# Reordering the attention units of a fused attention and two-layer feed-forward kernel

## The diff under test

The order inside a TensorE unit becomes first values, scores, second values, turning; values and outputs lag by one unit more. The sums of four are split by output column half: three matmuls on the lower 64 columns, one on the upper. The adding of the first squares goes from VectorE to POOL. The unit numbers of the side work change: the first two units' weights earlier, all six token sums in unit 27, the whole root and the diagonal in unit 28, the halves of the sums of four in neighbouring units. After the last unit, products, turning and values are interleaved in another order, VectorE makes the last softmax sums before the first addition, and POOL divides by them before its input parts.

```diff
--- before.py
+++ after.py
@@ -47,7 +47,7 @@
 Q_PARTS = (0, 128, 356, 576)
 V_PARTS = (1, 3, NL)
 
-LAG_T, LAG_V, LAG_O = 3, 4, 5
+LAG_T, LAG_V, LAG_O = 3, 5, 6
 SRING = 4
 DRING = 4
 
@@ -85,15 +85,15 @@
 NPIECE1, NPIECE2 = 3 * J1, 2 * J2
 
 
-COMBINE_AT = ((13, 13, 14, 14), (22, 22, 23, 24))
-HIGH_AT = ((14, 14, 15, 15, 16, 16, 16), (23, 23, 24, 24, 25, 25, 25))
-POOL_LOW_AT = ((15, 15, 16, 16, 17), (25, 26, 26, 27, 28))
-DVE_LOW_AT = ((16, 17), (27, 28))
-SQUARES_AT = (17, 19, 22, 24)
-SUM_SQ_AT = (20, 23, 25)
-SUMS_AT = (26, 26, 26, 27, 27, 27)
-ROOT_AT = (28, 28, 28, 28, 28, 28, 29, 29, 29, 29, 29, 29)
-DIAG_AT = 29
+COMBINE_AT = ((11, 11, 12, 12), (16, 16, 17, 17))
+HIGH_AT = ((12, 12, 13, 13, 14, 14, 14), (17, 17, 18, 18, 19, 19, 19))
+POOL_LOW_AT = ((13, 13, 14, 14, 15), (18, 18, 19, 19, 20))
+DVE_LOW_AT = ((14, 15), (19, 20))
+SQUARES_AT = (16, 17, 23, 25)
+SUM_SQ_AT = (18, 24, 26)
+SUMS_AT = (27, 27, 27, 27, 27, 27)
+ROOT_AT = (28, 28, 28, 28, 28, 28, 28, 28, 28, 28, 28, 28)
+DIAG_AT = 28
 SPREAD_AT = (30, 32)
 NORM_AT = (31, 31, 31, 31, 32, 32, 32, 32)
 
@@ -105,9 +105,9 @@
 
 
 SUM_FOUR_AT = ((2, 3, 4, 5), (1, 2, 4, 5), (1, 2, 4, 5), (1, 2, 4, 5))
-POOL_V_AT = ((4, 6), (14, 16), (20, 22), (23, 25))
-KEEP_V_AT = ((5, 7), (15, 17), (21, 23), (24, 26))
-ADD_DOWN_AT = (2, 3, 4, 5)
+POOL_V_AT = ((5, 6), (14, 15), (20, 21), (23, 24))
+KEEP_V_AT = ((6, 7), (15, 16), (21, 22), (24, 25))
+ADD_DOWN_AT = (3, 4, 5, 6)
 
 BIASED = ((3,), (), (), (3,))
 
@@ -161,8 +161,8 @@
         vwin[0] = sb("vwin0", [128, NL, 2, GC], stack=att)
         sb("pad0", [128, 3504], stack=att)
         vd = [sb("vd0", [HK, 2, 2, GC], stack=att), None]
-        fours = sb("fours", [128, 2 * FPAD + HK - FSTEP // 2], stack=att)
-        sb("pad1", [128, 2780], stack=att)
+        fours = sb("fours", [128, 5 * FSTEP], stack=att)
+        sb("pad1", [128, 2779], stack=att)
         qs[1] = sb("qs1", [128, NH, SW], stack=att)
         kp[1] = sb("kp1", [128, NH, SW], stack=att)
         qd = sb("qd", [128, NH, SDP], stack=att)
@@ -638,6 +638,12 @@
                 x, y = (part(0, 1, 1), part(0, 0, 1)) if n == 2 else (part(0, 1, 0), xcomb[:, 1])
                 nc.gpsimd.tensor_tensor(xcomb[:, n], x, y, ALU.subtract).then_inc(xp_done, 1)
 
+            def first_sum(k):
+
+                pool.wait_ge(sq_done, k + 2)
+                ready(pool, ss_add, k)
+                nc.gpsimd.tensor_tensor(ssq[:, :], ssq[:, :], (tmp, nrm, tmp)[k][:, :], ALU.add).then_inc(ss_add, 1)
+
             for g in range(G_ALL):
                 b, i = group_of(g), g % NU
                 if g > 0:
@@ -654,13 +660,16 @@
                     for n, p in enumerate(POOL_LOW):
                         if POOL_LOW_AT[w][n] == g:
                             weights_low(w, p)
+                if g in SUM_SQ_AT:
+                    first_sum(SUM_SQ_AT.index(g))
+
             def x_low(p):
                 pool.wait_ge(xh_done, p + 1)
                 nc.gpsimd.tensor_tensor(xs[:, p, 1], x_source(0, p), xs[:, p, 0].bitcast(fp32),
                                         ALU.subtract).then_inc(xlp_done, 1)
 
+            normalise(G_ALL - 1)
             x_low(5)
-            normalise(G_ALL - 1)
             x_low(6)
             for u in range(1, NUF - 1):
                 for n in range(4):
@@ -828,8 +837,9 @@
                 nc.scalar.activation(sig[:, h], gt[:, h], ACT.Silu).then_inc(sig_done, 1)
 
 
+            keep_output(G_ALL - 6)
+            take_turned(G_ALL - 3)
             keep_output(G_ALL - 5)
-            take_turned(G_ALL - 3)
             first_copy(0)
             keep_output(G_ALL - 4)
             take_turned(G_ALL - 2)
@@ -1149,8 +1159,6 @@
                     for n, p in enumerate(DVE_LOW):
                         if DVE_LOW_AT[w][n] == g:
                             weights_low(w, p)
-                if g in SUM_SQ_AT:
-                    sum_squares(0, SUM_SQ_AT.index(g))
                 for n in range(12):
                     if ROOT_AT[n] == g:
                         first_root(n)
@@ -1201,8 +1209,8 @@
 
 
             x_low(0, 4)
+            sums(G_ALL - 1)
             add(0, 1)
-            sums(G_ALL - 1)
             for p in range(3, NP):
                 add(0, p)
             gated(0)
@@ -1440,10 +1448,12 @@
                 else:
                     pe.wait_ge(v_in[b], 16 * v_loads(0, NL))
                 ready(pe, vd_done, 2 * b + kt)
-                for u in range(2 * kt, 2 * kt + 3):
-                    c = FPAD + HK * kt - FSTEP * u
-                    last = mm(VF[0:HK, :], fours[:, c:c + HK], vwin[b % 2][:, u].rearrange("p x c -> p (x c)"),
-                              start=(u == 2 * kt), stop=(u == 2 * kt + 2))
+                for rows, k, units in ((halves[0], HK * kt, range(2 * kt, 2 * kt + 3)),
+                                       (halves[1], HK * kt + 64, range(2 * kt + 2, 2 * kt + 3))):
+                    for u in units:
+                        c = FPAD + k - FSTEP * u
+                        last = mm(VF[rows, :], fours[:, c:c + 64], vwin[b % 2][:, u].rearrange("p x c -> p (x c)"),
+                                  start=(u == units[0]), stop=(u == units[-1]), skip_group_check=True)
                 last.then_inc(vf_done, 1)
 
             def local_values(g, j):
@@ -1579,16 +1589,16 @@
 
             pe.wait_ge(consts, NCONST)
             for g in range(G_ALL):
-                qk(g)
                 old = g - LAG_V
                 if old >= 0 and local(old):
                     local_values(old, 0)
-                if g >= LAG_T:
-                    transposes(g - LAG_T)
+                qk(g)
                 if old >= 0 and local(old):
                     local_values(old, 1)
                 if old >= 0 and not local(old):
                     down_values(old)
+                if g >= LAG_T:
+                    transposes(g - LAG_T)
                 for v in range(NG):
                     if g in POOL_V_AT[v]:
                         fours_of_values(v, POOL_V_AT[v].index(g))
@@ -1598,16 +1608,18 @@
                 if g in SPREAD_AT:
                     spread(SPREAD_AT.index(g))
 
+            local_values(G_ALL - 5, 0)
             transposes(G_ALL - 3)
+            local_values(G_ALL - 5, 1)
+            product(0, 0)
             down_values(G_ALL - 4)
-            product(0, 0)
             transposes(G_ALL - 2)
+            product(0, 1)
             down_values(G_ALL - 3)
-            product(0, 1)
             product(0, 2)
             transposes(G_ALL - 1)
+            product(0, 3)
             down_values(G_ALL - 2)
-            product(0, 3)
             product(0, 4)
             down_values(G_ALL - 1)
             product(0, 5)
```

## The computation

```python
def _attn_ref(q, k, v):                      # factor = 4, Sd = S // 4
    q_d = q.reshape(B, H, Sd, factor, D).mean(axis=3)   # k_d, v_d alike
    out_d = sm_attn(q_d, k_d, v_d)           # softmax attention on 144 rows
    out_up = np.repeat(out_d, factor, axis=2)
    mask = np.abs(pos[:, None] - pos[None, :]) < factor
    ...                                      # masked softmax attention, all rows
    return out_up + out_local
...
x = attn_out.transpose(0, 2, 1, 3).reshape(B * S, H * D)      # 2304 x 512
rms = np.sqrt(np.mean(x * x, axis=-1, keepdims=True) + 1e-06)
xn = x / rms * rms_g
g = xn @ w_gate                                               # 512 x 1536
y = (silu(g) * (xn @ w_val)) @ w_out
r = np.maximum(y @ w_in, 0.0)                                 # 512 x 2048
return (r * r) @ w_out2
```

## Where the time went without the edit

| | before |
|---|---|
| time, median of 3 runs | 963.8 us (961.8 to 964.84) |
| profiled execution | 961.46 us, span 959.7 us |
| TensorE matmul busy | 926.0 us, 96% |
| VectorE / ScalarE / POOL busy | 66% / 45% / 60% |
| granted TensorE clock, mean | 0.991 |
| first product of the gated layer starts | 141.7 us into the span |

### One profiled run, no edit

The page is one execution under the profiler, slowest core; times in us unless marked ns, Lnnn a source line. Parts: engine busy times, 40 slices in busy tenths (PEclk is TensorE's granted clock), DMA queues, the critical chain, the costliest instruction groups (busy, mean ns, idle before and its releaser), DMA issues.

```text
span 959.7 us, 17641 instructions
## 1 busy us (share of the span) xinstructions
PE 926.0 (96%) x6136; PEld 829.7 (86%) x6136; DVE 636.5 (66%) x915; ACT 427.8 (45%) x1043; POOL 578.9 (60%) x620
## 2 busy tenths in 40 slices
PE   6999778999999999999999999999999999999998
PEld 5765667999989999999999998989898998989896
DVE  6677794678986668975555776667765456745353
ACT  3675475644465544465444464424342324423221
POOL 3376467787877867877667775555554445453520
PEclk9999879999999999999999999999999999999999
DMA  9741011322111111111111112121112101030101
GB/s 275 208 142 36 2 40 35 93 67 66 56 44 45 45 44 46 45 45 44 48 53 56 55 57 88 45 88 51 38 41 92 45 23 45 22 110 23 45 1 67
DMA packets 54288, 59.27 MB, mean 62 GB/s; under 512 B 5640, under 2 KB 46008, under 8 KB 54200
## 3 DMA queue, kind: packets, MB, share of 16 engines
q1 hardware_dynamic: 52616, 56.96, 19.2%
q10 hardware_dynamic: 1584, 1.18, 0.5%
HBM read 53.40 MB, written 4.72 MB: 61 GB/s over the span
## 4 chain that ended last, share of the span: by engine, by line
PE 77%; DVE 3%; issue 1%; ACT 1%; POOL 0%; DMA 0%; ACTq 0%; DVEq 0%
PE bank L1517 42%; PE bank L1572 20%; PE bank L1547 14%; DVE xs L1126 1%; DVE prod L1200 0%; ACT wst L750 0%; POOL wst L629 0%; DVE vt L1194 0%; ACT xs L784 0%; PE bank L1527 0%; DVE wst L1133 0%; DMA out_dram<-xT 0%; DVE gt L1194 0%; DVE wo L1239 0%; ACT xT L865 0%
## 5 line engine op out<-in xcount | busy, mean ns | idle before, releaser
L1517 PE MATMUL bank<-xs,wst 128*128 128x384 f32 x2520 | 503.3, 339 | 6.0 <-DVE vt L1194 2.2
L1517 PEld LDWEIGHTS bank<-xs,wst 128*128 128x128 f32 x2520 | 440.9, 188 | 30.9 <-issue 9.3
L629 POOL TENSOR_TENSOR wst<-wraw,wst 128x256 fp32r<-128x256 f32 x240 | 229.9, 976 | 134.7 <-ACT wst L750 133.0
L1572 PE MATMUL bank<-wo,gs 128*128 128x512 f32 x864 | 218.4, 393 | 1.4 <-ACT xT L865 0.8
L1547 PE MATMUL bank<-hb,wo 128*128 128x512 f32 x864 | 189.0, 336 | 1.3 <-DVE hb L1212 1.3
L1572 PEld LDWEIGHTS bank<-wo,gs 128*128 128x128 f32 x864 | 160.4, 188 | 29.8 <-DVE gs L1233 1.1
L1547 PEld LDWEIGHTS bank<-hb,wo 128*128 128x128 f32 x864 | 146.0, 188 | 9.9 <-issue 1.6
L1194 DVE TENSOR_TENSOR vt<-u,bank 128x384 f32<-128x384 f32 x120 | 66.2, 552 | 125.0 <-PE bank L1517 124.7
L750 ACT CAST wst<-wraw 128x256 fp32r<-128x256 f32 x360 | 123.1, 406 | 3.2 <-DMA wraw<-w_dram 2.5
L612 POOL TENSOR_TENSOR wraw<-wraw,stage 128x256 f32<-128x256 f32 x60 | 50.4, 841 | 101.4 <-DMA wraw<-w_dram 101.4
L828 ACT ACTIVATE sig<-gt 128x384 f32<-128x384 f32 x72 | 37.9, 526 | 125.5 <-DVE gt L1194 124.4
(11 more groups left out here) (113 smaller groups left out, 996.9 us busy)
## 6 DMA issues: line engine op xcount, KB each, us to landing
wraw<-w_dram SPq DMA_DIRECT2D x180, 128.0 KB, 2.3
stage<-w_dram SPq DMA_DIRECT2D x60, 128.0 KB, 2.1
woraw<-w_dram SPq DMA_DIRECT2D x28, 256.0 KB, 2.9
out_dram<-xT SPq DMA_DIRECT2D x18, 256.0 KB, 3.0
vwin<-v_dram SPq DMA_DIRECT2D x32, 128.0 KB, 8.0
kp<-k_dram SPq DMA_DIRECT2D x3, 1152.0 KB, 8.5
qs<-q_dram SPq DMA_DIRECT2D x3, 1152.0 KB, 11.8
kp<-k_dram SPq DMA_DIRECT2D x2, 448.0 KB, 7.4
```

The source lines that it names most:

```text
L629: nc.gpsimd.tensor_tensor(b[:, 1, :], w_source(w, p), b[:, 0, :].bitcast(fp32), ALU.subtract).then_inc(wlp_done, 1)
L1517: last = mm(XY[s % 2][:, 0:HC], wst[:, u % 2, p, pw, 128 * k:128 * k + 128], xs[:, p, px, k, :], start=(p not in CONTINUES and i == 0 and ...
L1572: last = mm(ACC[t][:, :], gs[:, v % 2, m, px, 128 * t:128 * t + 128], wo[:, 2 * j + m, pw, :], start=(j == 0 and n < 18 and i == 0), stop= ...
```

## A guess before measuring

TensorE was taken to run without a break mid attention stage, so only later waits could be won. Terms -4.5 - 1.5 + 1.5 + 0.5 = -4.0, with 1.5 us more -5.5, gave 958.3 us, range 953.5 to 963.

## Timing with the edit

Run time stayed within half a per cent, up by 0.27%.

The changed kernel takes 965.21 us (median of 20 runs, 963.03 to 967.89) where the kernel before, on the same chip, takes 962.6 us (20 runs, 959.98 to 964.84). The ratio is 1.0027, with a 95% interval of 1.0018 to 1.0036: slower by 2.6 us. The profiled execution took 967.1 us.

A forecast was written before the change was run, and what follows sets the result against it.

The forecast's parts named there:

- Root, diagonal and weights: Near the end of the attention stage: diagonal ready near 110.5 us, when TensorE arrives, taking back 4.5 of 5.4 us waited.
- The last softmax sums before the first addition: Before the first gate products: the sums no longer stand behind an addition that came at 147.2 us, gaining about 1.5 us.
- TensorE and VectorE no longer stopping each other: In units 31 to 35: the two engines no longer stop each other, gaining some 1.5 us more.
- The fourth 512-wide matmul in a call of sums of four: In each call of sums of four: overlaps the other column half, costing nothing to 0.2 us a call, 0.5 in all.
- the strongest way to a slower kernel: Fourth matmul does not overlap, 7.4 us, and waits for copies grow by 4: near 968 us; slower given 0.09.
- The halves of the sums of four in neighbouring units: In the attention stage: second half waits for VectorE's copy in the same unit; waits of 2.3 us may grow by 1.5.
- The order values, scores, values, turning: Inside a TensorE unit of the attention stage: later turning and another order of values and scores cost zero.

## Review

### Why the prediction was wrong

The prediction was a gain of 5.5 us, from 963.8 to 958.3 us; measured was a loss of 2.6 us, from 962.6 to 965.2 us (0.27%). The main cause: two parts of the change that it priced at +1.5 us and at zero, the sums of four in neighbouring units and the new order inside a TensorE unit, together cost 6.9 us, more than the 4.3 us that the rest of the change gains. With both put back and the rest kept, the kernel took 958.5 us, 0.9955 of the time before; with both in it takes 1.0027 of it, and the difference of 0.0072 is 6.9 us. Of the 8.1 us between forecast and outcome, 5.4 lie in these two parts, and 2.7 in the rest, which was to gain 7.0 us and gained 4.3.

Where time is lost inside the attention stage is told below by the start of VectorE's maxima, which come once in every unit, in one execution of each kernel.

- Root, diagonal and weights, forecast at -4.5 us: right. TensorE's wait for the diagonal fell from 5.4 to 0.3 us, and between units 27 and 31 the changed kernel won 4.2 us on the kernel before. With the two harmful parts put back it won 3.7 us, and VectorE made the diagonal at 110.4 us, where 110.5 was forecast.
- The last softmax sums before the first addition, forecast at -1.5 us: not seen. With the two harmful parts put back, the kernel is 3.8 us ahead at unit 35, and its products behind the last turning start 3.8 us earlier (149.6 instead of 153.4 us), so nothing is won between. (Of these 3.8 us, 2.0 reach the end of that execution, 957.7 against 959.7 us.) From TensorE and VectorE no longer stopping each other another -1.5 us was forecast; 0.6 us is seen, between units 31 and 35, with and without the harmful parts.
- The fourth 512-wide matmul in a call of sums of four, forecast at nearly nothing, with its full price as the strongest way to a slower kernel: the forecast was right. At whole clock a call takes 2.76 to 2.80 us with three matmuls or with four. The Trainium skill (TensorEngine Tiling (Array Packing), Key Properties) says that different tiles can load weights and multiply in parallel; the 2.76 us agree. The time came out on the slower side, but not in this way.
- The halves of the sums of four in neighbouring units, forecast at +1.5 us from longer waits for VectorE's copy: the step that failed. In the kernel before, this alone costs 0.54% (0.37 to 0.72), 5.2 us, and the first group's halves alone 0.39% (0.24 to 0.55), 3.8 us. The waits for the copy were sized about right (they grow by 1.1 us with this change alone, by 2.9 in the changed kernel). What was left out is, first, that the call in unit 4 filled TensorE's time until VectorE had the first coarse queries ready; without it TensorE stands 1.1 us. Second, behind that stall the granted clock is at half, and the next call takes 5.1 us instead of 2.8.
- The order values, scores, values, turning, forecast at zero: also failed. Put back in the changed kernel, together with the lags and the mixing at the end, the old order gives 0.9977 instead of 1.0027 of the time before, 4.8 us. With the halves apart, the old order alone, with the longer lags kept, moves the time from 961.1 to 958.6 us (ratios 0.9986 and 0.9958, their intervals just touching). The longer lags and the new mixing after the last unit cost nothing that these runs show (0.9958 with them, 0.9955 without).

Either of the two harmful parts is enough for the early loss: at unit 9 the changed kernel is 3.8 us behind the kernel before, 4.3 with the old order and 3.1 with the halves apart (in their old units), and 0.1 ahead with both put back. Between units 9 and 27 only the two together lose much more, 4.9 us in the profiled execution, where TensorE has four further waits for copies (0.6, 2.5, 1.0 and 0.6 us, with the clock at 0.66 behind the longest; the kernel before has one of 1.7 us there). In the times the order alone costs 3.0 us and the halves alone 2.1, against 6.9 for both; the difference from a plain sum is within the intervals.

What the order does is only in part shown. With the halves apart, TensorE waits 1.9 us in unit 6 for VectorE's first copy in the new order and 1.5 in the old one, and only in the first does the clock fall: the call takes 5.35 us against 2.76. These are single executions, but the clock differs in the others too: its mean was 0.980 to 0.985 in all ten with the new order, and 0.989 to 0.991 in six of the seven with the old one. Besides, TensorE now asks for the old values before it may issue scores that wait for nothing. In unit 32 of the changed kernel it stands 2.3 us behind ScalarE's copy of an old output, which itself stands behind eight exponentials. TensorE's timeline, then ScalarE's:

```profile
125.50 1.13 PE L1480 MATMUL bank<-probT,vwin 64*64 64x58 f32 x16 [2.34 <-issue]
```

```profile
123.47 1.74 ACT L705 ACTIVATE prob<-bank,nml 128x64 f32<-128x64 f32 x8
125.06 0.34 ACT L750 ACTIVATE outd<-bank 128x144 f32<-128x144 f32 x1
```

The values start 0.1 us after that copy ends, and the clock is at 0.50 from 126 to 147 us. How much of that reaches the end was not measured apart: VectorE is busy in 20.2 of those 21 us, and from unit 31 to 35 the changed kernel loses nothing on the kernel before.

Why a stall of 1 to 2 us weighs so much early on is in the stretches: from 24 to 72 us TensorE of the kernel before has almost no idle time (0.6 us), so what is lost there cannot be made up before the root. Its busy times there (PE, PEld, DVE, ACT, POOL, then the granted clock):

```profile
24.00:72.00 48.00, 47.44 (x765) 34.55 (x761) 34.10 (x68) 33.14 (x111) 26.41 (x29) 1.00 0.58 175
```

With the first group's halves near alone, the 4.4 us lost at unit 9 are unchanged at unit 23; the 1.5 us that are added by unit 27 follow a fall of the clock behind a stall that the kernel before has too. The Trainium skill (TensorE: Matmul & The Clock Gate, Part 1) says that the clock is released by recent activity of the array and is otherwise at its lower level; the trace agrees in kind, with a granted clock of 1.00 before the stall of 1.9 us, 0.81 in it and 0.50 behind it.

What stays open: why the order goes with the clock's fall; how much of the wait in unit 32 reaches the end; and whether the later groups' halves cost anything of their own (5.2 less 3.8 us, with intervals that overlap).

### What to carry to other kernels

When a stage is bound by one in-order engine, price every move of filler work by what that engine does in the place which the work leaves: the sums of four in unit 4 stood in a gap, and moving them by one unit opened it, at 3.8 us. For TensorE reckon with half clock behind a new stall: where the clock fell, behind early stalls of 1.1 to 1.9 us, one call alone took 1.2 to 2.6 us longer. And be slow to put work that waits for others ahead of work that waits for nothing: values before scores cost some 2.6 us here with the halves apart, though by which wait is only in part shown.

### What the runs showed of the hardware that was not expected

Stalls of TensorE as short as 1.1 to 1.9 us, behind an otherwise busy stretch, were followed by a granted clock of about half (0.53 and 0.50) for the next 6 to 7 us. Yet the length of a stall did not decide: one of 1.5 us in nearly the same place left the clock at 1.00. At unit 7 these two schedules (halves apart, with the new and with the old order) were 3.3 us apart (3.25 and -0.02 us against the kernel before), of which the waits themselves explain 0.4.

Nor did the schedule alone decide. Before the first call of the last group the kernel before and the same kernel with only the first group's halves moved have run the same list since unit 7, and both stand 1.71 us; the clock stays at 1.00 in the first and falls to 0.50 in the second. With the halves apart and the new order, a stall of 2.78 us at that place left it at 1.00. The call in these three kernels, in this order:

```profile
85.33 2.77 PE L1445 MATMUL bank<-vwin,fours 128*72 128x512 f32 x6 [1.71 <-DVE vd L1029]
```

```profile
89.75 4.26 PE L1445 MATMUL bank<-vwin,fours 128*72 128x512 f32 x6 [1.71 <-DVE vd L1029]
```

```profile
88.56 2.76 PE L1455 MATMUL bank<-vwin,fours 128*64 128x512 f32 x8 [2.78 <-DVE vd L1039]
```

Executions of one kernel differ in the same way: of 19 of the kernel before, eight had a mean granted clock of 0.988 to 0.990 and a median of 961.3 us, eleven 0.982 to 0.986 and 963.1 us. Why the clock falls behind one stall and not behind another is not known.
